# The gated block's output product in plain 32-bit operands instead of high and low parts

## What was changed

The output product of the second part takes `w_out2` and the gated rows as they are, in `float32`, with one matmul where there were three. The splits of `w_out2` (four tiles) and of the gated rows (four per batch) are gone, with their buffers and semaphores. The gated rows get four buffers of their own in place of two.

```diff
-        wr = sb("wr", [P, 2 * KT * F + 2 * ST * S + 2 * GT * D], F32R)
-        ar = sb("ar", [P, 2 * ST * G + 2 * GT * S], F32R)
+        wr = sb("wr", [P, 2 * KT * F + 2 * FT * D], F32R)
+        ar = sb("ar", [P, 2 * FT * max(WIDTH)], F32R)
...
-        raw_out2 = carve(qk, 6 * G, GT // 2, D)
-        raw_out2_late = [carve(vp, ST * S, D), prob_t[:, HEADS // 2:HEADS, :].rearrange("p i n -> p (i n)")]
+        wout2_pair = carve(qk, 6 * G, GT // 2, D)
+        wout2 = [wout2_pair[:, 0, :], wout2_pair[:, 1, :], carve(vp, ST * S, D),
+                 prob_t[:, HEADS // 2:HEADS, :].rearrange("p i n -> p (i n)")]
...
-        uv_raw = carve(vp, 0, 2, S)
+        uv = [carve(vp, 0, S), carve(vp, S, S), carve(vp, 4 * S, S), carve(tmp, (GT + 1) * S, S)]
...
             def out_tiles(s):
                 def part(d, c, tiles):
-                    return product(pair_bank(d)[:, c, :], lambda a, t: wout2[a][:, t, d * P:(d + 1) * P],
-                                   lambda a, t: uv[a][:, t, c * HALF:(c + 1) * HALF], tiles, GT)
-                pe.wait_ge(late_lo, len(late))
+                    for t in tiles:
+                        last = mm(pair_bank(d)[:, c, :], wout2[t][:, d * P:(d + 1) * P],
+                                  uv[t][:, c * HALF:(c + 1) * HALF], start=t == 0, stop=t == GT - 1)
+                    return last
+                if s == 0:
+                    pe.wait_ge(out2_loaded, 48)
                 for d in range(2):
                     pe.wait_ge(uv_done, GT * s + 3 + d)
-                    pe.wait_ge(uv_lo, GT * s + GT - 1)
                     for c in range(2):
                         part(d, c, range(GT - 1))
-                pe.wait_ge(uv_lo, GT * s + GT)
+                pe.wait_ge(uv_done, GT * s + GT)
...
-            def uv_high(s):
-                for d in range(GT):
-                    act.wait_ge(uv_done, GT * s + d + 1)
-                    nc.scalar.activation(uv[0][:, d, :], uv_raw[:, d % 2, :], ACT.Copy).then_inc(uv_hi, 1)
...
             u_steps(0)
-            act.wait_ge(out2_loaded, 48)
-            for i in range(N_SPATIAL, len(late)):
-                late_high(i)
             for s in range(0, B - 1):
-                uv_high(s)
                 v_steps(s + 1)
                 out_copies(s)
...
-                if n >= 2:
-                    dve.wait_ge(uv_lo, n - 1)
                 dve.wait_ge(u_relud, GT * s + GT)
                 dve.wait_ge(vs_filled, n + 1)
-                vec.tensor_tensor(two(uv_raw[:, d % 2, :]), pair_bank(d), two(u_relu[:, d, :]), ALU.mult
+                vec.tensor_tensor(two(uv[d]), pair_bank(d), two(u_relu[:, d, :]), ALU.mult
                                   ).then_inc(uv_done, 1)
-            def uv_low(s, d):
-                dve.wait_ge(uv_hi, GT * s + d + 1)
-                vec.tensor_tensor(uv[1][:, d, :], uv_raw[:, d % 2, :], uv[0][:, d, :].bitcast(F32),
-                                  ALU.subtract).then_inc(uv_lo, 1)
```

More of the change, by code:

```diff
@@ L96, in program @@
         wsp = [carve(wr, 2 * WI + h * ST * S, ST, S) for h in range(2)]
-        wout2 = [carve(wr, 2 * WI + 2 * ST * S + h * GT * D, GT, D) for h in range(2)]
         GW = max(WIDTH)
@@ L100, in program @@
         vn = [carve(ar, h * ST * G, ST, G) for h in range(2)]
-        uv = [carve(ar, 2 * ST * G + h * GT * S, GT, S) for h in range(2)]
         xt = [carve(xr, h * KT * XW, KT, XW) for h in range(2)]
@@ L245, in program @@
         uv_done = sem("uv_done")
-        uv_hi = sem("uv_hi")
-        uv_lo = sem("uv_lo")
         o_filled = sem("o_filled")
@@ L337, in program @@
                       wsp[1][BIAS_LO:BIAS_LO + 1, ST - 1, :])))
-        N_SPATIAL = len(late)
-        late += [split_tile(raw_out2[:, i] if i < 2 else raw_out2_late[i - 2], wout2, i) for i in range(GT)]
         @block.sync
@@ L407, in _ @@
             for i in range(2):
-                sp.dma_start(raw_out2_late[i], w_out2_t[:, GT // 2 + i, :]).then_inc(out2_loaded, 16)
+                sp.dma_start(wout2[GT // 2 + i], w_out2_t[:, GT // 2 + i, :]).then_inc(out2_loaded, 16)
             sp.wait_ge(in2_lo, N_PIECES)
-            sp.dma_start(raw_out2, w_out2_t[:, 0:GT // 2, :]).then_inc(out2_loaded, 16)
+            sp.dma_start(wout2_pair, w_out2_t[:, 0:GT // 2, :]).then_inc(out2_loaded, 16)
             for s in range(0, B):
@@ L674, in _ @@
             pe.wait_ge(bias_row, 3)
-            pe.wait_ge(late_lo, N_SPATIAL)
+            pe.wait_ge(late_lo, len(late))
             for s in range(0, B - 1):
@@ L867, in out_copies @@
                     nc.scalar.activation(two(o_sb[:, d % 2, :]), pair_bank(d), ACT.Copy).then_inc(o_copied, 1)
-            v_steps(0, range(N_SPATIAL))
+            v_steps(0, range(len(late)))
             u_steps(0)
-            act.wait_ge(out2_loaded, 48)
-            for i in range(N_SPATIAL, len(late)):
-                late_high(i)
             for s in range(0, B - 1):
-                uv_high(s)
                 v_steps(s + 1)
@@ L882, in _ @@
                     act.wait_ge(o_sent[i], 16 * (s + 1) * (KT // 2))
-            uv_high(B - 1)
             out_copies(B - 1)
@@ L1134, in gate_product @@
                 n = GT * s + d
-                if n >= 2:
-                    dve.wait_ge(uv_lo, n - 1)
                 dve.wait_ge(u_relud, GT * s + GT)
                 dve.wait_ge(vs_filled, n + 1)
-                vec.tensor_tensor(two(uv_raw[:, d % 2, :]), pair_bank(d), two(u_relu[:, d, :]), ALU.mult
+                vec.tensor_tensor(two(uv[d]), pair_bank(d), two(u_relu[:, d, :]), ALU.mult
                                   ).then_inc(uv_done, 1)
-            def uv_low(s, d):
-                dve.wait_ge(uv_hi, GT * s + d + 1)
-                vec.tensor_tensor(uv[1][:, d, :], uv_raw[:, d % 2, :], uv[0][:, d, :].bitcast(F32),
-                                  ALU.subtract).then_inc(uv_lo, 1)
             split_tail(0)
-            v_steps(0, range(N_SPATIAL))
-            for i in range(N_SPATIAL, len(late)):
-                late_low(i)
+            v_steps(0, range(len(late)))
             dve.wait_ge(late_lo, len(late))
@@ L1159, in _ @@
                         split_x2(s, d + 1)
-                    uv_low(s, d)
                 if s % 2:
@@ L1165, in _ @@
                 gate_product(B - 1, d)
-                uv_low(B - 1, d)
         @block.gpsimd
```

## The computation

```python
# 1: attention over a window of 64 positions: 4 batches, 8 heads, 576 positions, head size 64
x = softmax(masked(q @ k.T / 8)) @ v                  # laid out as [4, 576, 512]
# 2: first part
h = np.maximum(x @ w_in, 0.0)                         # w_in 512 x 1024
x = (h * sigmoid(conv3(h))) @ w_out                   # w_out 1024 x 512
# 3: second part
h = np.maximum(x @ w_in2, 0.0)                        # w_in2 512 x 1024
u, v = h[..., :512], h[..., 512:]
v_n = (v - mu) / np.sqrt(var + 1e-06)
v_s = np.einsum('ts,bsd->btd', w_spatial, v_n) + b_spatial[None, :, None]
gated = u * v_s
return (gated @ w_out2).astype(np.float32)            # w_out2 512 x 512
```

## The kernel as it stood

| | before |
|---|---|
| time, median of 3 runs (lowest to highest) | 502.63 us (502.48 to 504.14) |
| span of the profiled execution | 503.9 us |
| TensorE matmul (PE) busy | 480.2 us, 95%, 3776 instructions |
| TensorE weight load (PEld) busy | 434.6 us, 86% |
| VectorE (DVE) busy | 270.6 us, 54% |
| ScalarE (ACT) busy | 250.8 us, 50% |
| share of the chain that ended last | PE 83%, ACT 6%, DVE 5%, DMA 2% |

### One profiled run, no edit

How to read it: one execution, slowest core, us unless ns; L and a number is a source line. 1 busy time by engine, 2 the same in 40 slices (tenths; PEclk the granted TensorE clock), 3 DMA queues, 4 the chain that set the end, 5 groups by cost and what they waited for, 6 DMA issues and landing times.

```text
span 503.9 us, 9327 instructions
## 1 busy us (share of the span) xinstructions
PE 480.2 (95%) x3776; PEld 434.6 (86%) x3776; DVE 270.6 (54%) x481; ACT 250.8 (50%) x657; POOL 87.4 (17%) x152
## 2 busy tenths in 40 slices
PE   4699599999999999999999999999999999999997
PEld 3589489888888888888899989989998999989997
DVE  2569975598548956497349644834054503550030
ACT  3679854686439835586058474335213621261212
POOL 2482133041312232142012110000000100010000
PEclk9689989999999999999999999999999999999999
DMA  8941144002330312001500600001000010002002
GB/s 326 392 123 61 43 132 184 1 1 65 126 105 1 105 43 85 1 0 46 186 2 1 202 0 1 0 1 63 32 2 2 27 68 1 0 1 95 1 0 96
DMA packets 13439, 33.03 MB, mean 66 GB/s; under 512 B 1362, under 2 KB 1362, under 8 KB 13396
## 3 DMA queue, kind: packets, MB, share of 16 engines
q1 hardware_dynamic: 13396, 32.43, 18.6%
HBM read 27.71 MB, written 4.72 MB: 64 GB/s over the span
## 4 chain that ended last, share of the span: by engine, by line
PE 83%; ACT 6%; DVE 5%; DMA 2%; issue 1%; POOL 1%; SPq 1%; POOLq 0%; ACTq 0%; DVEq 0%
PE dense L430 44%; PE pt_ps L430 9%; PE score L430 8%; PE pt_ps L641 6%; PE score L641 6%; PE dense L501 4%; PE pt_ps L479 4%; PE score L465 2%; DMA qk<-qk_steps 2%; ACT vp L693 1%; DVE wr L928 1%; POOL ident L1275 1%; PE score L452 1%; DVE negmax L894 1%; DVE qk L1080 1%
## 5 line engine op out<-in xcount | busy, mean ns | idle before, releaser
L430 PE MATMUL dense<-xr,wr 128*128 128x512 f32 (+2 forms) x480 | 101.2, 371 | 0.7 <-DVE xr L913 0.7
L430 PE MATMUL dense<-ar,wr 128*128 128x512 f32 (+2 forms) x456 | 99.6, 374 | 1.3 <-DVE wr L928 1.3
L430 PEld LDWEIGHTS dense<-xr,wr 128*128 128x128 f32 x480 | 87.8, 188 | 13.3 <-DVE xr L913 0.9
L430 PEld LDWEIGHTS dense<-ar,wr 128*128 128x128 f32 x456 | 82.3, 188 | 12.8 <-DVE wr L928 1.9
L951 DVE SCALAR_TENSOR_TENSOR tmp<-tmp,taps 128x512 f32<-128x512 f32 (+2 forms) x80 | 57.0, 713 | 23.8 <-ACT tmp L743 22.3
L1202 POOL TENSOR_TENSOR vp<-vp,recip 128x1024 f32<-128x1024 f32 x17 | 32.6, 1917 | 102.4 <-DVE recip L907 102.4
L693 ACT ACTIVATE vp<-score,bias 128x128 f32<-128x128 f32 x128 | 45.0, 382 | 10.4 <-DVE bias L898 9.1
L430 PE MATMUL dense<-wr,xr 128*128 128x512 f32 x216 | 49.7, 390 | 0.0
L430 PEld LDWEIGHTS dense<-wr,xr 128*128 128x128 f32 x216 | 40.4, 188 | 8.2
L735 ACT ACTIVATE tmp<-dense 128x512 f32<-128x512 f32 (+2 forms) x40 | 22.0, 549 | 33.1 <-PE dense L430 33.1
L1275 POOL TENSOR_TENSOR ident<-ident,minus_half 128x1 f32<-128x1 f32 x18 | 9.9, 548 | 151.6 <-DVE ident L1070 151.6
(11 more groups left out here) (105 smaller groups left out, 705.3 us busy)
## 6 DMA issues: line engine op xcount, KB each, us to landing
vp<-v_rows SPq DMA_DIRECT2D x32, 256.0 KB, 3.7
qk<-qk_steps SPq DMA_DIRECT2D x10, 768.0 KB, 4.5
out_t<-vp SPq DMA_DIRECT2D x16, 288.0 KB, 2.1
x2keep<-w_in SPq DMA_DIRECT2D x2, 1024.0 KB, 9.1
qk<-w_in SPq DMA_DIRECT2D x1, 2048.0 KB, 8.0
qk<-qk_steps SPq DMA_DIRECT2D x3, 512.0 KB, 5.0
x2keep<-w_out SPq DMA_DIRECT2D x1, 1280.0 KB, 13.3
vp<-w_spatial_t SPq DMA_DIRECT2D x1, 1152.0 KB
```

The lines of the kernel that those rows point to most:

```text
L430: last = mm(dst, stationary(a, t), moving(c, t), start=(t == 0 and n == 0), stop=(t == of - 1 and n == 2))
```

## A guess before measuring

The prediction took TensorE to bound the second part. Dearer matmuls at 128 places (+13.6 us) and the hidden copy (-1.2 us) summed to +12.4 us, 515.0 us, 8 in 10 between 511.0 and 519.0; slower 0.93.

## On the chip

Run time went up by 2.3%.

| | before | after |
|---|---|---|
| time, median of 4 runs each on one chip (lowest to highest) | 502.56 us (501.23 to 504.14) | 514.62 us (512.98 to 516.18) |
| ratio, 95% interval | | 1.0232 (1.0195 to 1.027) |
| span of the profiled execution | 503.9 us | 511.3 us |
| TensorE matmul busy | 480.2 us, 95% | 488.3 us, 96% |
| TensorE weight load busy | 434.6 us | 429.9 us |

The change makes the kernel slower by 12.1 us in these runs. VectorE lost 13.7 us of work and ScalarE 13.1 us, and TensorE gained 8.1 us.

The account below looks back on a forecast made before the run.

Parts of the forecast that it names:

- Plain 32-bit means four passes: Output product: a plain 32-bit matmul leaves two records of two passes each, about 504 ns against 398 for three float32r matmuls.
- the rival of one pass: Output product: a record is one pass, a matmul 265 ns, the time about 485 us; faster was given 0.05.
- two readings behind the forecast: Attention's records: 109 ns for 128 transposed columns, and mean durations less some 175 ns, both read as two passes per plain record.
- The overhead of a record: Output product: each plain record has 12 ns beyond its 240 ns of columns, so about 504 ns per matmul, +13.6 us.
- The splits free almost nothing: Second part: VectorE and ScalarE are about half busy, so removing their splits frees almost nothing.
- The idle time given back: Output product: TensorE's waits for ScalarE's late copy of the first output tile vanish behind a slower product, -1.2 us.

## Review

### Why the prediction was right

**Forecast and outcome.** Forecast were 515.0 us, between 511 and 519, and slower; measured were 514.62 us. The main cause is the price of the matmul. One matmul of 288 columns in plain 32-bit operands takes 485 ns and replaces three float32r matmuls of 132.5 ns (397.5 ns) in a product that ran back to back on the engine that bounds the kernel. That makes 128 x 87.5 ns = 11.2 us more. Below, the time of the second part is the stretch from one fixed matmul near its start (behind ScalarE's copy in the first u half) to the end of the last copy, in one trace of each kernel.

**Plain 32-bit means four passes, read from the attention's matmuls: right.** The forecast read two records for each matmul and two passes for each record, and so about four times 120 ns. The trace after has 16 records for the 8 matmuls of one output tile, where 24 float32r records stood, and they come every 242.5 ns. With half the columns for each matmul a record took 122.5 ns, so the time goes with two passes of the columns, and the rival of one pass (265 ns for a matmul, 485 us in all) is out. Of the two readings behind the forecast, one was weaker than it looked. It took the 109 ns of attention's transposing records for two passes of 128 columns. But a float32r matmul of 144 columns, with 60 ns of columns, was later seen to take 111.7 ns, so 109 ns fits one pass held up by something else as well. The other reading did tell the two apart: a record's mean duration, less some 175 ns, gave two passes for attention's value matmuls, and in the trace after it gives 409 - 175 = 234 ns, near two passes of 120. The Trainium skill, in "FP8 and Floating Point Precision", section "TensorE Precision Notes", says that true FP32 takes four passes through the array; by that rule an estimate of the matmul's columns is 4 x 120 = 480 ns, and the 485 ns of the trace agree.

**The overhead of a record: the term that was mis-sized.** The forecast gave a plain record the 12 ns that a float32r matmul has beyond its columns, 504 ns for a matmul. It measured 2.5 ns for a record, so 485 ns, and the forecast's +13.6 us were 11.2. The 12 ns came from another format and did not carry over. The Trainium skill, in "TensorE: Matmul & The Clock Gate", section "Wait — 56ns, not 53.3ns?", gives about 2.5 ns over N / 2.4 for matmuls issued back to back at the full clock. The plain records agree with it if the 2.5 ns are counted once for both passes (242.5 and 122.5 ns). The float32r ones don't: 132.5 ns at 288 columns and 227.5 at 512 (10.92 us for 48) are 12.5 and 14.2 over, and for them the measurement decides. Where those 12 to 14 ns come from is open: they hardly change from 288 to 512 columns.

**The splits free almost nothing: right.** VectorE and ScalarE lost 13.7 and 13.1 us of work. With the plain product and all splits still made, the second part took 202.75 us, against 202.83 and 202.84 with the splits gone. With the splits gone (all but ScalarE's four high parts of `w_out2`) and three matmuls kept, it took 193.58 us against 193.48 in the kernel before. The total of that kernel was 504.15 us against 504.06.

**The idle time given back: right, a little more than forecast.** Forecast were 1.2 us. The two waits of 0.60 us are gone, since a slower product now ends its second tile after ScalarE's copy. The forecast had nothing for a second gain. The 24 matmuls of the third output tile, behind the copy, took 3.38 to 3.44 us in each of the four batches of the kernel before, where the 24 of the fourth tile took 3.18, so 0.9 us more in all. In the kernel after, the 16 records in their place took 3.92 to 4.00 us against 3.88, 0.2 us more in all. Why they are slower is not tested. Together that is about 1.9 us given back. 11.2 - 1.9 = 9.3 us, and the second part took 9.36 us longer in the two traces. The place of the copy as cause was tested. Moving it ahead of ScalarE's last v steps, in the kernel before, made the second part 1.30 us shorter.

**Why 12.1 us were measured, and 9.4 stand in the traces.** The two terms give 9.3 us, and the sum of the forecast was 12.4: 2.4 us too much for the matmuls and 0.7 us too little given back. That it met the 12.1 us between the medians of 502.56 and 514.62 to 0.3 us is luck. Even 9.3 us more would have lain inside the stated range (511.9 us), near its lower end. The other 2.7 us are put down to the scatter of the start, which fits the traces but isn't tested by itself. In the first 30 us TensorE's granted clock differs from run to run (0.50, 0.55, 0.89 and 1.00 between 20 and 30 us in four traces), and the second part began between 303.4 and 309.0 us in them, though the instructions up to there are the same. In a repeat with 6 runs of the change and 17 of before, the medians lay 10.3 us apart, and the ratio was 1.0189 (1.0150 to 1.0228), which is 7.6 to 11.5 us and holds the 9.4. The interval from the first four runs of each kernel (1.0195 to 1.027, 9.8 to 13.6 us) begins just above 9.4.

### What to carry to other kernels

Price a change of number format by the matmuls in the array: here one plain 32-bit matmul costs 485 ns where three of high and low parts cost 398, so the work saved on half-busy engines bought nothing, and a third fewer records cost 11 us of matmul time. When the matmuls do get fewer, look at who must copy their output: with two float32r matmuls per tile (the gated rows rounded once, so a less exact result) the kernel gained 5.5 us (498.4 against 503.9 us), and 16.5 us (487.4) once ScalarE's copy was moved ahead of its last v step. With one matmul (the low parts of the weights left out as well) only 1.9 us more came (485.6), since TensorE waited for the copies again. To see a change of 1 us in a kernel whose start scatters by more than 5, compare the traces between two points on either side of it.

### What the runs showed of the hardware that was not expected

- In the output product (128x128 weight tiles of 32-bit numbers) records came no closer than 111.7 ns at the full clock, in either format: 144 columns in float32r and two passes of 96 columns in plain operands both gave it, though the columns need 60 and 80 ns. Attention's transposing records of 128 columns came every 109 ns, so it isn't one fixed number for all. Cutting matmuls in two made the float32r kernel 32.5 us slower and left the plain one as it was (512.8 against 514.3 us). The Trainium skill, in "TensorE: Matmul & The Clock Gate", section "LDWEIGHTS (loading the stationary operand)", gives a weight load as its columns / 1.2, an estimate of 107 ns for 128 columns; the floor in the traces is 5 ns above it. That the weight load makes the floor is not shown: no run changed the weight tile alone.
- TensorE's clock fell with the engine at work all the time. With float32r matmuls of 96 columns, back to back, the granted clock went from 1.00 to 0.50 (1.2 GHz) 4 to 5.5 us into each batch's output product and stayed there to its end; a matmul then took 213.3 ns, and the kernel 683 us against 504. With float32r matmuls of 144 columns, and with plain ones of 96, whose records also came every 111.7 ns, it stayed at 1.00. Why is open.
- With two float32r matmuls per tile, three waits of TensorE (1.92 and twice 2.71 us) were each followed by a granted clock of 0.55 to 0.77 in the next 2 to 3 us: 16 matmuls took 3.92 us where they take 2.28. Each wait cost about 1.6 us more than its length. The length alone doesn't decide it: with one matmul per tile a wait of 2.09 us left the clock at 1.00 in the second batch. Waits of 0.2 to 0.6 us left it at 1.00 in the kernel before and in the one with two matmuls and the copy ahead.
- A plain 32-bit matmul of the output product leaves two records in the trace, each with a weight load of its own and, by its 242.5 and 122.5 ns, two passes; a float32r matmul leaves one, and so does a transpose of plain 32-bit data (8 records for the 8 transposes of a step).
